# Turning attention probabilities on VectorE in 32x32 blocks instead of on TensorE, with the attention spread by columns

### What is the reference?

```python
scores = scale * np.matmul(q_c, k_c.transpose(0, 1, 2, 4, 3))     # chunks of 64 x 64
scores = scores - np.max(scores, axis=-1, keepdims=True)
attn = np.exp(scores)
attn = attn / (np.sum(attn, axis=-1, keepdims=True) + 1e-09)
out = np.matmul(attn, v_c)
...
h = np.maximum(x @ w_in, 0.0)
u, v = (h[..., :d_ff // 2], h[..., d_ff // 2:])
v_n = (v - mu) / np.sqrt(var + 1e-06)
v_s = np.einsum('ts,bsd->btd', w_spatial, v_n) + b_spatial[None, :, None]
gated = u * v_s
return (gated @ w_out).astype(np.float32)
...
h = xt @ U @ V
u = x + h.transpose(0, 2, 1)
ch = np.maximum(u @ w_ch1, 0.0) @ w_ch2
return (u + ch).astype(np.float32)
```

### What does the change do?

In the three passes (the first pair keeps the old way) VectorE transposes the probabilities in 32x32 blocks: two instructions of 128 partitions move the blocks that stay in their partitions, and four of 32 partitions those that change the quarter. They write to one of two buffers in SBUF. TensorE's transposes and ScalarE's copy go for these tiles. The values products take halves of partitions in another order, and `v` is loaded by four transfers instead of three to match. The steps of attention are now laid among the `u`, `spatial` and `y` products by their columns instead of among the `spatial`, gate and `y` steps by their number.

```diff
 
     groups = []
     for k in range(T + 2):
-        tick = tick_steps(k, True, False)
-        groups += [[s for s in tick if s[0] in ("scores", "values", "exp")], [s for s in tick if s[0] in ("normalise", "turn")]]
-    return [g for g in groups if g]
+        tick = dict(tick_steps(k, True, False))
+        groups += [[(s, tick[s]) for s in ("scores", "values", "exp") if s in tick],
+                   [(s, tick[s]) for s in ("normalise",) if s in tick]]
+    return groups
+
+
+COLUMNS_OF = {"u": GN * 12, "spatial": HS * (3 * KC + 2), "y": DM * 12, "gate": 0}
+
+
+def spread_evenly(products, groups):
+
+    total = sum(COLUMNS_OF[stage] for stage, _ in products)
+    steps, done, n = [], 0, 0
+    for product in products:
+        while n < len(groups) and n * total <= done * len(groups):
+            steps += groups[n]
+            n += 1
+        steps.append(product)
+        done += COLUMNS_OF[product[0]]
+    return steps + [s for g in groups[n:] for s in g]
 
 
 def with_u(ticks):
...
 
 def pair_steps():
 
-    return U + spread(SPATIAL + Y, attention_groups()) + v_steps()
+    return spread_evenly(U + SPATIAL + Y, attention_groups()) + v_steps()
 
 
 def last_pair_steps():
...
         v_in = put("v_in", [P, 3, DM], F32)
         p_sb = put("p_sb", [P, 2, KC, 2, CH], F32)
         pt_sb = put("pt_sb", [P, DM], F32)
+        pt_b = put("pt_b", [P, DM], F32)
 
         ident = put("ident", [P, P], F32)
         stat = put("stat", [P, 3, 6], F32)
...
                 elif t == 0 and not first:
                     sp.wait_ge(values_done, T * m)
                 src = qkv[m, t, :, 2].rearrange("p (h c d) -> p h c d", h=KC, c=2)
-                dst = v_in[:, t % 3].rearrange("p (h c d) -> p h c d", h=KC, c=2)
-                sp.dma_start(dst[:, :, 0], src[:, :, 0]).then_inc(v_landed[t % 3], 16)
-                for e in range(2):
-                    rows, other = slice(e * CH, (e + 1) * CH), slice((1 - e) * CH, (2 - e) * CH)
-                    sp.dma_start(dst[rows, :, 1], src[other, :, 1]).then_inc(v_landed[t % 3], 16)
+                dst = v_in[:, t % 3].rearrange("p (h x d) -> p h x d", h=KC, x=2)
+                if first:
+                    sp.dma_start(dst[:, :, 0], src[:, :, 0]).then_inc(v_landed[t % 3], 16)
+                    for e in range(2):
+                        rows, other = slice(e * CH, (e + 1) * CH), slice((1 - e) * CH, (2 - e) * CH)
+                        sp.dma_start(dst[rows, :, 1], src[other, :, 1]).then_inc(v_landed[t % 3], 16)
+                else:
+                    for c in range(2):
+                        for e in range(2):
+                            rows, other = slice(c * CH, (c + 1) * CH), slice(e * CH, (e + 1) * CH)
+                            sp.dma_start(dst[rows, :, e], src[other, :, c]).then_inc(v_landed[t % 3], 16)
 
             load_qk(0, 0)
             load_qk(0, 1)
...
                     dve.wait_ge(recip_done, n + 1)
                     nc.vector.tensor_tensor(p_sb[:, t % 2], p_sb[:, t % 2], srcp[:, s].unsqueeze(3).broadcast_to([P, KC, 2, CH]),
                                             ALU.mult).then_inc(probs_done, 1)
+                    if not first:
+                        dve.wait_ge(probs_done, n + 1)
+                        dve.wait_ge(values_done, n - 1)
+                        pt = (pt_sb, pt_b)[t % 2][:].rearrange("p (n x q) -> p n x q", n=2 * KC, x=2)
+                        probs = p_sb[:, t % 2].rearrange("p h e (x k) -> p (h e) x k", x=2)
+                        for x in range(2):
+                            last = nc.vector.transpose(pt[:, :, x], probs[:, :, x])
+                        last.then_inc(turn_based, 1)
+                        dve.wait_ge(turn_based, n - T + 1)
+                        for c in range(2):
+                            for x in range(2):
+                                rows = slice(c * CH + x * HB, c * CH + (x + 1) * HB)
+                                other = slice(c * CH + (1 - x) * HB, c * CH + (2 - x) * HB)
+                                last = nc.vector.transpose(pt[rows, :, 1 - x], probs[other, :, x])
+                        last.then_inc(turn_copied, 1)
                 elif step == "values":
                     dve.wait_ge(x_hi, n + 1)
                     nc.vector.tensor_tensor(x_tile(1, t), x_ps, x_tile(0, t), ALU.subtract).then_inc(x_lo, 1)
...
 
             def attention(m, step, t):
                 n = T * m + t
-                first = isinstance(m, int)
+                first = m == 0
                 if step == "scores":
                     pe.wait_ge(qk_landed[t % 2], 16 * ((5 - t % 2) * m + t // 2 + 1))
                     if not (first and n == 0):
...
                                 last = nc.tensor.matmul(s_ps[cols, e ^ c, h], q[rows, h, cols], k[rows, h, cols],
                                                         start=True, stop=True)
                     last.then_inc(scores_done, 1)
-                elif step == "turn":
-                    if first and t == 0:
+                elif step == "turn" and first:
+                    if t == 0:
                         pe.wait_ge(ident_ready, 1)
                     pe.wait_ge(probs_done, n + 1)
-                    if not (first and n == 0):
+                    if n > 0:
                         pe.wait_ge(x_lo, n)
                     for h in range(KC):
                         last = nc.tensor.transpose(ps[:, 6, h * P:(h + 1) * P],
                                                    p_sb[:, t % 2, h].rearrange("p e k -> p (e k)"), ident[:])
                     last.then_inc(turn_done, 1)
                 elif step == "values":
-                    pe.wait_ge(v_landed[t % 3], 48 * (3 * m + t // 3 + 1))
+                    pe.wait_ge(v_landed[t % 3], 48 * (t // 3 + 1) if first else 48 * 3 + 64 * (3 * (m - 1) + t // 3 + 1))
                     pe.wait_ge(turn_copied, n + 1)
                     if not (first and n == 0):
                         pe.wait_ge(x_lo, n)
                     pe.sem_inc(pe_waited, 1)
-                    v = v_in[:, t % 3].rearrange("p (h c d) -> p h c d", h=KC, c=2)
+                    v = v_in[:, t % 3].rearrange("p (h x d) -> p h x d", h=KC, x=2)
+                    pt = (pt_b if t % 2 and not first else pt_sb)[:].rearrange("p (h x q) -> p h x q", h=KC, x=2)
                     for h in range(KC):
                         for c in range(2):
                             for e in range(2):
-                                out_rows, rows = slice(e * CH, (e + 1) * CH), slice((e ^ c) * CH, (e ^ c) * CH + CH)
-                                cols = slice(h * P + c * CH, h * P + (c + 1) * CH)
-                                last = nc.tensor.matmul(x_ps[out_rows, c, h], v[rows, h, c], pt_sb[rows, cols],
+                                out_rows = slice(e * CH, (e + 1) * CH)
+                                half, v_slot, p_slot = (e ^ c, c, c) if first else (c, e, e ^ c)
+                                rows = slice(half * CH, (half + 1) * CH)
+                                last = nc.tensor.matmul(x_ps[out_rows, c, h], v[rows, h, v_slot], pt[rows, h, p_slot],
                                                         start=True, stop=True)
                     last.then_inc(values_done, 1)
 
```

More of the change, by code:

```diff
@@ L31 @@
 CH = 64
+HB = CH // 2
 PAIRS = B // 2
@@ L50 @@
 ITEMS = 7
-ARENA = 212000
+ARENA = 212480
 EPS_LN = 1e-6
@@ L403, in program @@
         lv_rem = put("lv_rem", [P, 2, P], F32R)
-        lu_raw = put("lu_raw", [P, KC + 1, R], F32)
+        lu_raw = put("lu_raw", [P, KC + 1, R], F32, place["pt_b"])
         lv_raw = put("lv_raw", [P, S], F32, place["zx_h"])
@@ L447, in program @@
             scores_done max_done shift_done exp_done sum_done sume_done recip_done probs_done turn_done turn_copied
-            values_done x_hi x_lo
+            turn_based values_done x_hi x_lo
             v_done v_relu v_stat v_aggr v_vare v_rstd v_norm v_hi v_lo u_done u_relu
@@ L473, in program @@
          scores_done, max_done, shift_done, exp_done, sum_done, sume_done, recip_done, probs_done, turn_done, turn_copied,
-         values_done, x_hi, x_lo,
+         turn_based, values_done, x_hi, x_lo,
          v_done, v_relu, v_stat, v_aggr, v_vare, v_rstd, v_norm, v_hi, v_lo, u_done, u_relu,
@@ L1011, in attention @@
                     if not (first and n < 2):
-                        dve.wait_ge(turn_done, n - 1 if t else n)
+                        if first:
+                            dve.wait_ge(turn_done, n - 1)
+                        else:
+                            dve.wait_ge(turn_copied, n - 1 if t else n)
                     nc.vector.tensor_tensor(p_sb[:, t % 2].rearrange("p h e k -> p e h k"), s_ps,
```

### What did one profiled run look like?

One profiled execution on the slowest core, in us unless ns is written; L12 is line 12 of the kernel. 1 busy time (PEld: TensorE's weight loads), 2 busy tenths in 40 slices (PEclk: granted clock), 3 DMA queues, 4 the chain that ended last, 5 costly groups with the idle time before them and its releaser, 6 DMA issues.

```text
span 1321.2 us, 25070 instructions
## 1 busy us (share of the span) xinstructions
PE 1294.2 (98%) x9792; PEld 1160.1 (88%) x9792; DVE 691.1 (52%) x1213; ACT 556.4 (42%) x1147; POOL 251.1 (19%) x333
## 2 busy tenths in 40 slices
PE   5999999999999999999999999999999999999998
PEld 4898889889988997889889898999999989899997
DVE  7759246824863455755545644543643443434434
ACT  4533333423332436655555545444633333333332
POOL 5412111210221145500000000004920111001110
PEclk9999999999999999999999999999999999999999
DMA  9224302420431149445446434327623553245521
GB/s 314 68 73 126 124 0 72 131 88 1 113 97 44 47 129 317 153 176 184 144 175 207 160 134 179 144 90 275 225 95 145 208 208 124 102 190 208 194 96 47
DMA packets 107533, 185.12 MB, mean 140 GB/s; under 512 B 46433, under 2 KB 54753, under 8 KB 107169
## 3 DMA queue, kind: packets, MB, share of 16 engines
q1 hardware_dynamic: 96624, 148.19, 33.4%
q0 software_dynamic: 10800, 35.40, 7.2%
HBM read 112.77 MB, written 70.78 MB: 139 GB/s over the span
## 4 chain that ended last, share of the span: by engine, by line
PE 92%; DVE 4%; ACT 1%; DMA 1%; issue 1%; POOL 1%; SPq 1%; DVEq 0%; ACTq 0%
PE ps L1212 20%; PE ps L1213 19%; PE ps L1214 19%; PE ps L1394 9%; PE ps L1393 9%; PE ps L1392 9%; PE ps L1254 1%; PE ps L1229 1%; DMA qk_in<-in_qkv 1%; PE ps L1239 1%; PE ps L1383 1%; PE ps L1371 1%; POOL c1w L724 1%; PE ps L1314 1%; PE ps L1313 1%
## 5 line engine op out<-in xcount | busy, mean ns | idle before, releaser
L1392 PE MATMUL ps<-u_items,c1w 128*128 128x256 f32 x848 | 239.8, 283 | 1.2 <-POOL c1w L724 1.2
L1394 PE MATMUL ps<-u_items,c1w 128*128 128x256 f32 x848 | 239.9, 283 | 0.0
L1393 PE MATMUL ps<-u_items,c1w 128*128 128x256 f32 x848 | 239.8, 283 | 0.0
L1212 PE MATMUL ps<-c,hid 128*128 128x512 f32 x576 | 228.8, 397 | 0.0
L1213 PE MATMUL ps<-c,hid 128*128 128x512 f32 x576 | 227.2, 395 | 0.0
L1214 PE MATMUL ps<-c,hid 128*128 128x512 f32 x576 | 224.5, 390 | 0.0
L1147 DVE TENSOR_TENSOR prods<-prods 128x512 f32<-128x512 f32 x72 | 51.8, 720 | 268.7 <-ACT prods L957 268.7
L1392 PEld LDWEIGHTS ps<-u_items,c1w 128*128 128x128 f32 x848 | 161.7, 191 | 11.8 <-POOL c1w L724 1.6
L1393 PEld LDWEIGHTS ps<-u_items,c1w 128*128 128x128 f32 x848 | 161.7, 191 | 9.2
L1394 PEld LDWEIGHTS ps<-u_items,c1w 128*128 128x128 f32 x848 | 161.7, 191 | 0.0
L1214 PEld LDWEIGHTS ps<-c,hid 128*128 128x128 f32 x576 | 108.3, 188 | 24.8
(11 more groups left out here) (145 smaller groups left out, 2787.8 us busy)
## 6 DMA issues: line engine op xcount, KB each, us to landing
items_d<-u_items SPq DMA_DIRECT2D x63, 512.0 KB, 3.5
u_items<-items_d SPq DMA_DIRECT2D x43, 512.0 KB, 9.3
qk_in<-in_qkv SPq DMA_DIRECT2D x36, 512.0 KB, 4.1
late_items<-items_d SPq DMA_DIRECT2D x20, 512.0 KB, 12.6
zx_raw<-x SPq DMA_DIRECT2D x36, 256.0 KB, 3.1
xu<-x SPq DMA_DIRECT2D x36, 256.0 KB, 3.0
u_d<-xu SPq DMA_DIRECT2D x36, 256.0 KB, 3.2
part_d<-o_sb POOLq DMA_DIRECT2D x36, 256.0 KB, 2.7
```

Of the source, the lines that this page charges most:

```text
L1212: nc.tensor.matmul(outs, lh, rh, start=first, stop=False)
L1392: nc.tensor.matmul(o, hi, u[:, 0, c], start=first and c == 0, stop=False, skip_group_check=True)
L1393: nc.tensor.matmul(o, hi, u[:, 1, c], start=False, stop=False, skip_group_check=True)
L1394: last = nc.tensor.matmul(o, lo, u[:, 0, c], start=False, stop=stop and c == 1, skip_group_check=True)
```

### How long did it take before?

| | before |
|---|---|
| median of 3 runs, us | 1324.32 (1324.04 to 1324.9) |
| profiled execution: its time, us | 1322.88 |
| profiled execution: its span, us | 1321.2 |
| TensorE busy, us (share) | 1294.2 (98%) |
| VectorE busy, us (share) | 691.1 (52%) |
| ScalarE busy, us (share) | 556.4 (42%) |
| share of TensorE in the chain that ended last | 92% |
| VectorE, a tile's maximum, shift, sum, small addition, reciprocal, multiplication and low part: means 0.685, 0.691, 0.679, 0.722, 0.203, 0.692, 0.683 us | 4.36 together |
| VectorE, one bias addition; one gate subtraction (512 or 576 wide, with 0.264 more for the last 64 of the second batch) | 0.751; 0.735 to 0.755 |

### Faster or slower?

The kernel now needs 1.9% more time.

The changed kernel takes 1348.8 us (median of 6 runs, 1348.43 to 1350.98) against 1324.18 us for the kernel before on the same chip: 24.6 us more, ratio 1.0186 with a 95% interval of 1.0173 to 1.0199. That is clear of the noise, but still under the 2% from which a kernel is called slower here. The prediction had the direction of the likelier side, but its time, 1327 us, and its upper end, 1340 us, are too low.

The account below looks back on a forecast made before the run. TensorE and VectorE were both taken to set the time where attention runs among spatial products. Per pass, some 5 us of waits against 4 saved made three passes some 3 us longer: 1327 us, range 1313 to 1340.

Parts of the forecast that it names:

- the likelier side: Whole kernel: the change makes it slower, chance 0.48, against 0.30 for faster and 0.22 for the same.
- What TensorE saves by giving up the turn: In the passes, TensorE sheds four transposes and the refill behind them: 0.44 us a tile, 4 us a pass, 12 us over three.
- A tile's transposes: On VectorE in the passes: six transposes of 256 elements a lane, estimated at 0.35 us each, 2.1 us a tile.
- VectorE then owes some 43 us: Before the first y product: about five full tiles, 34 us, plus seven bias additions and six gate subtractions, 10 us.
- Some 5 of these 7 us return as waits: Spatial products: of VectorE's 43 us against TensorE's 36, some 5 us come back at the bias additions, against 4 saved.
- TensorE's 36: TensorE's work before the first y product: 16 x 14 products of about 0.13 us, five tiles at about 1.6 us.
- After that the y products hide what is left: From the first y product on, VectorE's remaining debt was to be hidden behind the y products; no size of its own.
- The even spread eases this: In the passes, three of 22 attention groups move among the u products and the spatial products keep eleven; no time given.
- The other side: Passes: transposes take 0.28 us or overlap, VectorE keeps up, nearly all 12 us are won: 1314 us; faster had chance 0.30.

### Why was the prediction too low?

**The main cause.** In the three passes VectorE's six transposes a tile make VectorE the engine that sets the time of the spatial stage (from a pass's first spatial product to its first y product) and delays the first y products, and TensorE stands still for it. With the four 32-partition transposes left out, and everything else of the change in place, the kernel took 1306.5 us instead of 1348.8: by the ratios to the kernel before about 41 us less, for 27 tiles x 1.74 us = 47 us of VectorE. The ledger of TensorE's time against the kernel before, from the three passes of the profiled executions: its idle time in the spatial and y stages (the y stage runs to the first v product) rose from 4.5 to 32.4 us (+27.9), 8.5 us went by at the lower clock, and the transposes taken off it gave back 27 x 0.44 = 11.9 us. Together that is +24.5 us, where the spans of these two executions differ by 26.0 and the medians by 24.6; 1.5 us are not found. The ledger says where TensorE's time went; the 8.5 us are not a cause of their own, as the paragraph on the clock shows.

**What TensorE saves by giving up the turn: right.** The forecast was 0.44 us a tile, 4 us a pass. With the even spread alone the spatial and y stages are 38.68 and 30.42 us without idle time; with VectorE's two large transposes in place of TensorE's turn and no more, they are 36.55 and 28.96, of which 0.25 is idle. That is 3.84 us a pass, 0.43 us a tile.

**A tile's transposes: too small.** The forecast said 0.35 us each, 2.1 us a tile, as an estimate. They measured 0.436 us for each of the four small ones and about 0.39 us for each of the two large ones (0.77 for the pair): 2.6 us of VectorE's time, the short gaps included. Over nine tiles that is 4.5 us a pass more than forecast.

**"VectorE then owes some 43 us" before the first y product: right. "Some 5 of these 7 us return as waits", so a spatial stage of 36 + 5 = 41 us: wrong.** VectorE was busy 43.5 us in that stage, and the stage lasted 47.7. The 43 is met with some luck: the transposes in the stage came to 14.2 us instead of about 11 (five tiles and a part at 2.1), while neighbouring instructions overlap by 2.0 us in all and the small addition took 0.61 us instead of 0.72. TensorE's 36 is close to the 36.3 us that it was busy with the small transposes left out, though the forecast's own terms, 16 x 14 x 0.13 and 5 x 1.6, add up to 37. The step that failed is the one from busy time to elapsed time. The forecast let VectorE's debt be partly forgiven because TensorE may run ahead by one product, and let VectorE work without a pause. Instead no part was forgiven and 4.2 us of VectorE's own pauses came on top: in the second pass it waited 2.0 us for ScalarE's part of the gate and 0.7 us for the exponential, and the rest lies between instructions (219.31 to 267.02 us: total, times, longest):

```profile
DVE vg_l L1121 <- ACT vg_h L863: 2.0, 3, 0.7
DVE ssum L1046 <- ACT p_sb L808: 0.7, 1, 0.7
```

This term was mis-sized by 6.7 us a pass, 20 us in all, and it is the largest error.

**"After that the y products hide what is left": wrong.** The y stage took 32.06 us; without the four small transposes it took 28.96. Some 3 us a pass were still lost there, because the attention that is mixed into this stage waits for VectorE too. In the second pass TensorE stood still for 2.7 us of it: 1.7 us ahead of a values product (L1299), which waits for VectorE's low part, and 1.0 us ahead of the scores (L1272).

```profile
PE ps L1299 <- DVE xT L1071: 1.7, 1, 1.7
PE ps L1272 <- issue: 1.0, 1, 1.0
```

The first y product itself waited 2.8 us for a bias addition, but that wait ends the spatial stage and is part of its 47.7 us. The two errors, 6.7 and 3.1 us a pass, make 29 us, more than the 21.6 us by which the forecast was short; the gain of the even spread, for which its sum has no term, takes 5.4 us of that back, and some 2 us stay open.

**The clock: not in the sum, and it hardly mattered.** The forecast counted no change of TensorE's clock. Where TensorE stood still often, its granted clock fell to half, the 1.2 GHz level, for some microseconds: 0.93 to 1.00 on average by spatial stage, and 0.50 throughout from 372 to 376 us. Summing (1 - granted clock) over the three passes in steps of 2 us gives 8.5 us. It gives 0 in the kernel before, in that kernel with the even spread alone, and in the changed kernel without the small transposes; 6.8 with the transposes as a step of their own, and 13.6 with the turn on VectorE and the old spread. These slow stretches did not make the stages longer. At mean clocks of 1.00, 0.96 and 0.93 the three spatial stages took 47.76, 47.71 and 47.72 us, while TensorE's idle time in them fell from 10.3 to 8.8 and 7.6; at 0.95, 1.00 and 0.95 the three y stages took 32.05, 32.06 and 32.07 us. VectorE set the time, and a slower TensorE only stood still for less of it. A small cost is not excluded: of the six executions the two with the lowest mean clock, 0.989 against 0.991 to 0.994, took 1349.8 and 1351.0 us, the others 1348.4 to 1348.9. The Trainium skill ("TensorE: Matmul & The Clock Gate", "Part 1: The HAM clock gate") says that the clock has two levels, 1.2 and 2.4 GHz, and is set by how busy TensorE has been; the trace agrees. In the changed kernel's second pass the spatial products start 0.13 us apart until TensorE waits 1.64 us ahead of the scores and 1.18 us ahead of the next spatial product; from 242.20 to 244.84 us they start 0.24 us apart, and then 0.13 us again. TensorE's timeline there:

```profile
237.09 0.30 PE L1358 MATMUL ps<-ws_h,stack 128*128 128x288 f32 x1
237.22 0.29 PE L1359 MATMUL ps<-ws_l,stack 128*128 128x288 f32 x1
239.16 0.69 PE L1272 MATMUL ps<-qk_in 64*64 64x64 f32 x32 [1.64 <-issue]
239.91 0.69 PE L1299 MATMUL ps<-pt_sb,v_in 64*64 64x64 f32 x32
241.79 0.61 PE L1255 MATMUL ps<-ws_h,vg_h 128*128 128x288 f32 x1 [1.18 <-DVE gt L1115]
242.20 0.44 PE L1256 MATMUL ps<-ws_l,vg_h 128*128 128x288 f32 x1
242.44 0.44 PE L1257 MATMUL ps<-ws_h,vg_l 128*128 128x288 f32 x1
```

**"The even spread eases this": right, and undervalued.** Put alone into the kernel before, it makes it 5.4 us faster (1317.5 against 1322.9 us), because the kernel before was already short of VectorE among the spatial products (VectorE busy 39.3 of 43.9 us, TensorE idle 1.5 us in each spatial stage: 4.5 of the 5.4 us). The turn on VectorE alone, with the old spread, takes 1358.4 us. Beside the spread, the turn on VectorE therefore costs 1.0186 - 0.9958 = 2.3%, about 30 us, and not 24.6.

**The other side.** The forecast's way to a faster kernel, 1314 us, asked for transposes of 0.28 us, or ones that overlap, 1.7 us a tile. They take 0.39 to 0.44 us each; only the two large ones overlap, by 0.08 us. VectorE does keep up when it spends 0.77 us a tile on them, with the four small ones left out (1306.5 us); whether it would at 1.7 us no run shows.

### What carries over to other kernels?

Before work is moved from a busy engine to one that looks half idle, read the busy time of both in the stage where it lands: VectorE's 52% of the span was 39.3 of 43.9 us in the stage that mattered. Once an in-order engine is the fuller one of a stage, count all that it gets as elapsed time, with its own pauses on top. The clock of the engine that waits for it may fall as well, but while the other engine sets the time this adds little: here stages of equal work were equally long at 0.93 and at 1.00. When a change has two parts, time each alone: here the spread gained 5.4 us and the transposes lost about 30.

### What did the hardware show that was not expected?

A transpose of 32 partitions by 256 elements costs VectorE 0.436 us, no less than one of 128 partitions at 0.424 us (both f32), so the four moves between quarters cost as much as four full ones.

One of VectorE's smallest instructions, the addition to 128x8 sums, took 0.17 us in 22 of its 36 executions in the changed kernel, and 0.88 to 0.91 us in the twelve that began while GpSimd was multiplying in the passes. In the second pass of the changed kernel it starts at 242.36 and takes 0.89 us, so it ends at 243.25. GpSimd's multiplication in the timeline of the same stretch:

```profile
241.81 1.41 POOL L702 TENSOR_TENSOR gt<-gt,uT 128x576 f32<-128x576 f32 x1 [7.82 <-DVE gt L1115]
```

That one ends at 243.22, 0.03 us before the addition. In the kernel before the same pair ends at 92.53 and 92.50 us. The addition thus seems to wait for the whole of GpSimd's instruction, which made it 0.72 us on average in the passes before; the case has no run with GpSimd's product taken away. The Trainium skill ("SBUF — State Buffer", "Who interferes with whom") says that VectorE and GpSimd share a pair of ports that one of them holds for a whole instruction, and that a tensor_scalar can need it while a reduction does not; the trace agrees, since the reduction, which runs beside GpSimd's product for its last 0.51 us, keeps its 0.67 us, and the product its 1.41.
